# Attention kernel: second buffers for raw q, k and values, weight slabs split at other places, another order on GpSimd

**Profile.** How to read it: one execution, slowest core, us unless ns; L and a number is a source line. 1 busy time by engine, 2 the same in 40 slices (tenths; PEclk the granted TensorE clock), 3 DMA queues, 4 the chain that set the end, 5 groups by cost and what they waited for, 6 DMA issues and landing times.

```text
span 876.7 us, 15753 instructions
## 1 busy us (share of the span) xinstructions
PE 817.0 (93%) x5245; PEld 709.2 (81%) x5246; DVE 438.0 (50%) x898; ACT 382.7 (44%) x751; POOL 190.7 (22%) x208
## 2 busy tenths in 40 slices
PE   4888887899999999999999999997899999999994
PEld 3777776789899889989989988985678888888883
DVE  5677766476565555555556546587541111111110
ACT  2657756455544553453454445571242222222221
POOL 3558777421200100020020020002211111111110
PEclk9969988999999999999999999998899999999998
DMA  9988997111010000000000001220521111111110
GB/s 145 194 157 181 181 189 109 53 30 43 1 37 1 1 36 0 0 36 0 0 0 36 0 0 59 74 97 36 180 85 36 48 36 48 39 43 44 40 36 15
DMA packets 87664, 51.43 MB, mean 59 GB/s; under 512 B 63937, under 2 KB 76737, under 8 KB 87617
## 3 DMA queue, kind: packets, MB, share of 16 engines
q1 hardware_dynamic: 84496, 40.87, 22.3%
q0 software_dynamic: 3120, 9.96, 3.4%
HBM read 41.38 MB, written 9.70 MB: 58 GB/s over the span
## 4 chain that ended last, share of the span: by engine, by line
PE 78%; POOL 5%; SPq 4%; DVE 4%; DMA 3%; issue 3%; ACT 2%; DVEq 0%; POOLq 0%; ACTq 0%
PE ps L1417 8%; PE ps L1527 8%; PE ps L1529 8%; PE ps L1528 8%; PE ps L1418 7%; PE ps L1419 7%; PE ps L1380 7%; PE ps L1385 7%; PE ps L1379 7%; SPq L389 2%; DMA vdraw<-in_v_dram 2%; PE ps L1550 2%; PE ps L1434 1%; PE ps L1261 1%; POOL WA L529 1%
## 5 line engine op out<-in xcount | busy, mean ns | idle before, releaser
L729 ACT ACTIVATE Eb<-ps 128x384 f32<-128x384 f32 x96 | 47.2, 492 | 141.5 <-PE ps L1385 141.4
L1040 DVE TENSOR_SCALAR Tb<-Eb 128x384 f32<-128x384 f32 x96 | 35.4, 369 | 131.6 <-ACT Eb L729 131.6
L1379 PE MATMUL ps<-xh,WA 128*128 128x384 f32 x288 | 97.0, 337 | 0.8 <-DVE xT L944 0.8
L1380 PE MATMUL ps<-xh,WA 128*128 128x384 f32 x288 | 97.7, 339 | 0.0
L1417 PE MATMUL ps<-WA,gh 128*128 128x512 f32 x216 | 86.8, 402 | 1.3 <-DVE gl L991 1.3
L542 POOL TENSOR_TENSOR xl<-xT,xh 128x384 fp32r<-128x384 f32 x24 | 26.7, 1145 | 280.4 <-ACT xh L701 280.4
L1419 PE MATMUL ps<-WA,gl 128*128 128x512 f32 x216 | 85.4, 395 | 0.0
L1418 PE MATMUL ps<-WA,gh 128*128 128x512 f32 x216 | 85.2, 394 | 0.0
L738 ACT ACTIVATE Rb<-Tb 128x384 f32<-128x384 f32 x96 | 50.5, 526 | 60.9 <-DVE Tb L1042 60.9
L1222 DVE TENSOR_TENSOR hTl<-ps,hTh 128x1024 fp32r<-128x1024 f32 x19 | 23.3, 1225 | 96.5 <-ACT hTh L792 96.5
L1050 DVE TENSOR_TENSOR Eb<-Eb,Rb 128x384 f32<-128x384 f32 x96 | 53.7, 560 | 32.6 <-ACT Rb L740 32.6
(11 more groups left out here) (229 smaller groups left out, 1784.3 us busy)
## 6 DMA issues: line engine op xcount, KB each, us to landing
wsraw<-in_moe_w_dram SPq DMA_DIRECT2D x32, 256.0 KB, 3.7
qraw<-in_q_dram SPq DMA_DIRECT2D x32, 144.0 KB, 4.6
kraw<-in_k_dram SPq DMA_DIRECT2D x32, 144.0 KB, 4.6
vdraw<-in_v_dram SPq DMA_DIRECT2D x16, 288.0 KB
y_rows<-yrow SPq DMA_DIRECT2D x6, 768.0 KB, 3.6
vwin<-in_v_dram SPq DMA_DIRECT2D x32, 122.5 KB
Wraw<-in_moe_w_in_dram SPq DMA_DIRECT2D x12, 256.0 KB, 4.7
Wraw<-in_moe_w_out_dram SPq DMA_DIRECT2D x12, 256.0 KB, 6.2
```

The source lines that it names most:

```text
L1379: pe.matmul(dst, hi, xh[:, kk, :], start=(kk == 0), stop=False)
L1380: pe.matmul(dst, lo, xh[:, kk, :], start=False, stop=False)
```

**Old kernel.**

- time, median of 3 runs: 877.6 us (873.29 to 877.96)
- profiled execution, its own time: 878.46 us
- its span: 876.7 us
- TensorE busy: 817.0 us (93%)
- VectorE (DVE), ScalarE (ACT), GpSimd (POOL) busy: 438.0, 382.7, 190.7 us
- mean granted TensorE clock: 0.972 of full
- one ACT cast of half a slab (L670), median: 617 ns
- one POOL subtraction of half a slab (L529), median: 1272 ns
- POOL waits for raw values (L499), 0 to 225 us: 20.5 us, 9 times
- raw values' transfer within the chain of waits, 0 to 290 us: 5.8% of that stretch

**Reference program.**

```python
# attention, per head: 4 batches, 8 heads, 576 positions, 64 columns; factor 4
q_d, k_d, v_d = means over groups of 4 positions          # 144 positions
out_d = softmax(scale * q_d @ k_d.T) @ v_d                # pooled attention
out_up = np.repeat(out_d, factor, axis=2)
scores = np.where(abs(i - j) < factor, scale * q @ k.T, -1e9)
out_local = softmax(scores) @ v                           # local attention
x = (out_up + out_local)  as [2304, 512]

# FFN, 512 -> 2048 -> 512
h = x @ w_in
g = h * np.tanh(np.log1p(np.exp(h)))
y = g @ w_out

# experts: argmax of y @ w_gate + bias picks one of 8; relu(y @ w1[e]) @ w2[e], times the gate
```

**Patch.** Raw q, raw k and the raw values get two buffers each, with a semaphore per buffer, so that q and k are loaded up to two groups ahead and the values before the previous ones are summed. Ten slabs (12 before) are staged in Wraw, loaded at periods 2, 4, 6, 8, 12, 12, 13, 13, 14 and 14; the first four are split in the attention, one period (high) and two periods (low) after their load. The other twelve are split in FFN block 0, by ACT one per step from step 0 on. The last six slabs are loaded after the attention into WBraw, which has the place of WB. In a period POOL first normalises and then sums the values (the other way round before); the small tables are loaded in period 1; pooled scores of period 0 come before the turning.

```diff
@@ buffers
-        NWA = 12
+        NWA = 10
...
-        vdraw = alloc(att, "vdraw", [KD, 2, 2, FACT, D])
+        vdraw = alloc(att, "vdraw", [KD, 2, 2, 2, FACT, D])
...
-        qraw = alloc(att, "qraw", [P, NCH, ROW, 2, D])
-        kraw = alloc(att, "kraw", [P, NCH, ROW, 2, D])
+        qraw = alloc(att, "qraw", [P, 2, NCH, ROW, 2, D])
+        kraw = alloc(att, "kraw", [P, 2, NCH, ROW, 2, D])
...
+        late = ExitStack()
+        WBraw = alloc(late, "WBraw", [P, (NF - NWA) * SLAB])
+        late.close()
...
-        SLAB_HI, SLAB_LO = 1, 2
+        IN_ATT = 4
+        LOAD_SLAB = (2, 4, 6, 8, 12, 12, 13, 13, 14, 14)
+
+        def slabs_loaded(p):
+            return [j for j in range(NWA) if LOAD_SLAB[j] == p]
+
+        def slabs_hi(p):
+            return [j for j in range(IN_ATT) if LOAD_SLAB[j] + 1 == p]
+
+        def slabs_lo(p):
+            return [j for j in range(IN_ATT) if LOAD_SLAB[j] + 2 == p]
@@ SyncE: loads
-                wait(sp, turned, 6 * g - 6 + 3 * is_k + 3 if g else 0)
+                wait(sp, turned, 6 * (g - 2) + 3 * is_k + 3 if g >= 2 else 0)
...
-                wait(sp, vsum, p)
-                sp.dma_start(vdraw[:, :, :, :, :].rearrange("p h c r d -> p (h c) (r d)"), pooled_rows(p)
-                             ).then_inc(vdraw_in, 16)
...
+                wait(sp, vsum, p - 1)
+                sp.dma_start(vdraw[:, p % 2, :, :, :, :].rearrange("p h c r d -> p (h c) (r d)"), pooled_rows(p)
+                             ).then_inc(vdraw_in[p % 2], 16)
+
+            def load_slab(j):
+                s = wraw_in[j % NWIN]
+                wait(sp, w_hi, j - NWIN + 1)
+                sp.dma_start(raw_part(j, 0).rearrange("p (kk n) -> p kk n", kk=NK), win_v[:, :, ds(j * P, P)]
+                             ).then_inc(s, 16)
+                sp.dma_start(raw_part(j, 1), w_out[ds(j * P, P), :]).then_inc(s, 16)
 
             load_raw(0, 0)
             load_raw(0, 1)
+            load_raw(1, 0)
             load_pooled(0)
             load_windows(0)
-            load_small()
-            load_raw(1, 0)
             load_raw(1, 1)
             for p in range(NPAIR):
                 if p:
                     load_windows(p)
+                if p // 2 + 2 < NQUAD:
+                    load_raw(p // 2 + 2, p % 2)
                 if p + 1 < NPAIR:
                     load_pooled(p + 1)
-                if p < NWA:
-                    wait(sp, w_hi, p - 1)
-                    load_slab(p, raw_part(p, 0), raw_part(p, 1), wraw_in[p % 2])
-                if p // 2 + 2 < NQUAD:
-                    load_raw(p // 2 + 2, p % 2)
+                if p == 1:
+                    load_small()
+                for j in slabs_loaded(p):
+                    load_slab(j)
 
             sp.wait_ge(x_out, 3 * NPAIR)
             for j in range(NWA, NF):
-                sp.wait_ge(w_lo, j)
-                load_slab(j, yrow[:, 0, :], yrow[:, 1, :], wraw_in[j % 2])
+                load_slab(j)
@@ POOL
                     if e:
 
-                        pool.wait_ge(vsum, p + 1)
-                        wait(pool, w_lo, min(p - SLAB_LO + 1, NWA))
+                        wait(pool, vsum, p)
+                        wait(pool, w_lo, sum(len(slabs_lo(n)) for n in range(p)))
+                        if p == SPLIT_X + 1:
+                            pool.wait_ge(x_lo, NK)
...
             def period(p):
-                sum_v(p)
-                if 0 <= p - SLAB_LO < NWA:
-                    split_lo(p - SLAB_LO, raw_part(p - SLAB_LO, 0), raw_part(p - SLAB_LO, 1))
                 normalise_local(p)
                 normalise_pooled(p)
+                sum_v(p)
+                for j in slabs_lo(p):
+                    split_lo(j)
...
-            for j in range(NWA, NF):
-                split_lo(j, yrow[:, 0, :], yrow[:, 1, :])
+            for j in range(IN_ATT, NF):
+                split_lo(j)
@@ ACT: attention period, then FFN block
-                if 0 <= p - SLAB_HI < NWA:
-                    split_hi(p - SLAB_HI, raw_part(p - SLAB_HI, 0), raw_part(p - SLAB_HI, 1))
+                for j in slabs_hi(p):
+                    split_hi(j)
...
+                    if first_block and IN_ATT + j < NF:
+                        split_hi(IN_ATT + j)
                     act.wait_ge(t_done, c + 1)
...
-                    if first_block and j % 3 == 2 and NWA + j // 3 < NF:
-                        late_slab_hi(NWA + j // 3)
...
-                if isinstance(i, int) and i == 0:
-                    act.wait_ge(w_lo, NF)
@@ TensorE: attention period
+                if p == 0:
+                    pooled_scores(p)
                 if t:
                     next_turn(*t, 0)
-                if p < NPAIR:
+                if 0 < p < NPAIR:
                     pooled_scores(p)
```

More of the change, by code:

```diff
@@ L227, in raw_part @@
         def raw_part(j, which):
-            return Wraw[:, ds(j * SLAB + (which * 2 + 1) * DM, DM)]
+            t, jj = (Wraw, j) if j < NWA else (WBraw, j - NWA)
+            return t[:, ds(jj * SLAB + (which * 2 + 1) * DM, DM)]
         def e_part(slab, which, part):
@@ L249, in build @@
         small_in = sem("small_in")
-        raw_in = [sem("q_in"), sem("k_in")]
+        raw_in = [[sem("q_in0"), sem("q_in1")], [sem("k_in0"), sem("k_in1")]]
         vwin_in = [sem("vwin_in0"), sem("vwin_in1")]
-        vdraw_in = sem("vdraw_in")
-        wraw_in = [sem("wraw_in0"), sem("wraw_in1")]
+        vdraw_in = [sem("vdraw_in0"), sem("vdraw_in1")]
+        NWIN = 8
+        wraw_in = [sem("wraw_in%d" % n) for n in range(NWIN)]
         w_hi = sem("w_hi")
@@ L385, in load_raw @@
                 raw, src = (kraw, k) if is_k else (qraw, q)
-                wait(sp, turned, 6 * g - 6 + 3 * is_k + 3 if g else 0)
+                wait(sp, turned, 6 * (g - 2) + 3 * is_k + 3 if g >= 2 else 0)
                 for s in range(2):
                     for h in range(2):
-                        sp.dma_start(raw[s * D:(s + 1) * D, :, :, h, :].rearrange("p c r d -> p (c r) d"),
-                                     rows_of(src, g, s, h)).then_inc(raw_in[is_k], 16)
+                        sp.dma_start(raw[s * D:(s + 1) * D, g % 2, :, :, h, :].rearrange("p c r d -> p (c r) d"),
+                                     rows_of(src, g, s, h)).then_inc(raw_in[is_k][g % 2], 16)
             def load_windows(p):
@@ L399, in load_pooled @@
             def load_pooled(p):
-                wait(sp, vsum, p)
-                sp.dma_start(vdraw[:, :, :, :, :].rearrange("p h c r d -> p (h c) (r d)"), pooled_rows(p)
-                             ).then_inc(vdraw_in, 16)
-            def load_slab(j, dst_in, dst_out, s):
-                sp.dma_start(dst_in.rearrange("p (kk n) -> p kk n", kk=NK), win_v[:, :, ds(j * P, P)]).then_inc(s, 16)
-                sp.dma_start(dst_out, w_out[ds(j * P, P), :]).then_inc(s, 16)
+                wait(sp, vsum, p - 1)
[7 more added lines that the diff above has]
+                sp.dma_start(raw_part(j, 1), w_out[ds(j * P, P), :]).then_inc(s, 16)
             load_raw(0, 0)
             load_raw(0, 1)
+            load_raw(1, 0)
             load_pooled(0)
             load_windows(0)
-            load_small()
-            load_raw(1, 0)
             load_raw(1, 1)
@@ L495, in sum_v @@
             def sum_v(p):
-                pool.wait_ge(vdraw_in, 16 * p + 16)
+                pool.wait_ge(vdraw_in[p % 2], 16 * (p // 2) + 16)
                 wait(pool, pv, 3 * p - 5)
-                rows = vdraw[:, :, :, :, :].rearrange("p h c r d -> p (h c) r d")
+                rows = vdraw[:, p % 2, :, :, :, :].rearrange("p h c r d -> p (h c) r d")
                 pool.tensor_tensor(rows[:, :, 0:2, :], rows[:, :, 0:2, :], rows[:, :, 2:4, :], ALU.add
@@ L524, in normalise_pooled, with split_lo @@
                                    ).then_inc(pool_normed, 1)
-            def split_lo(j, src_in, src_out):
+            def split_lo(j):
                 pool.wait_ge(w_hi, j + 1)
-                for which, src in enumerate((src_in, src_out)):
-                    last = pool.tensor_tensor(w_part(j, which, 1), src, w_part(j, which, 0).bitcast(F32), ALU.subtract)
+                for which in range(2):
+                    last = pool.tensor_tensor(w_part(j, which, 1), raw_part(j, which), w_part(j, which, 0).bitcast(F32), ALU.subtract)
                 last.then_inc(w_lo, 1)
             def period(p):
-                sum_v(p)
-                if 0 <= p - SLAB_LO < NWA:
-                    split_lo(p - SLAB_LO, raw_part(p - SLAB_LO, 0), raw_part(p - SLAB_LO, 1))
                 normalise_local(p)
                 normalise_pooled(p)
+                sum_v(p)
+                for j in slabs_lo(p):
+                    split_lo(j)
             def x_part_lo(i):
@@ L665, in copy_od, with split_hi @@
                 act.mul(od[:, p % 2, :], bank(POOL_BANK, SD), 1.0 / FACT).then_inc(od_out, 1)
[L667 to L670, removed]
+            def split_hi(j):
```

(11 more changed lines are left out.)

**Estimate beforehand.** The prediction took the transfer queue to bound the attention stage: 16 us from eight periods without a slab, plus 3 us from buffers and POOL order, minus 3 us for crowded slabs, gave 16 us, so 861 us, range 854 to 868.

**Outcome.** New time over old: 0.988, so faster.

The kernel with the change takes 868.2 us (median of 4 runs, 864.36 to 871.3), the kernel before in the same measurement 877.8 us (median of 4). The ratio is 0.988, 95% interval 0.984 to 0.992: faster by 1.2%, 9.6 us. The forecast was 861 us with a range of 854 to 868; the median lies 0.2 us above that range's upper end. The direction was right, the size was 9.6 us where 16 us were forecast.

A forecast was written before the change was run, and what follows sets the result against it.

The forecast's parts named there:

- late loads bound the attention: Attention stage, the first 163 us: the transfer queue was claimed to bound it, at 173 GB/s between 60 and 145 us.
- the queue was busy all the time: Attention, 60 to 145 us: loads were said to keep the sixteen engines busy throughout, at 173 GB/s.
- The rival that fewer bytes buy nothing: Attention loads: 256-byte packets cost a fixed time, so little is gained; part of the slower case, near 885 us, chance 0.02.
- the first term, 16 us for periods without a slab: Attention: eight q or k periods without a slab take 8.0 instead of 10.0 us, 2.0 us less each, 16 us.
- TensorE's pace as 7.5 us: Attention: TensorE could turn a q or k period over in 7.5 us, as from 138.20 to 145.66 us.
- The terms for periods 12 to 15: Attention's end: second value buffer and POOL normalising first win 3 us; six slabs in periods 12 to 14 cost 2 to 3.
- The late splits were charged with nothing: FFN block 0: each split adds 1.2 us of ACT and 2.5 us of POOL per 4.2 us step, both free; no cost.
- The rival that was named on the slow side: FFN block 0: twelve splits each delay gate work by 1.2 us, 15 us lost; part of the slower case, chance 0.02.

**Why the prediction was right in direction and too large.**

**The main cause of the 9.6 us is where the slabs are loaded, together with the second buffers that let q and k be loaded early.** The first product of FFN block 0, which marks the end of the attention's scores, came at 150.28 us instead of 162.98. With the new buffers, the new order of POOL and the new places of the splits all kept, and only the loads of ten slabs moved back into periods 0 to 9, it came at 159.15 us, and the kernel took 877.1 us, the time of the kernel before (ratio 0.998, 0.996 to 1.000). With the splits moved back as well it came at 160.10 us (one trace each): the splits' own time on ACT and POOL, and ACT's waits for slabs that have not landed, add about 1 us. The place of the loads is not enough by itself. With the slabs where the change puts them, but the waits of one buffer for q, k and values and POOL's old order, the first FFN product came at 167.00 us; with the second buffer of q and k given back it came at 153.03 us. In this order of the queue the gain needs both.

**That late loads bound the attention of the kernel before is right; that the queue was busy all the time is not.** A run moved DVE's bias tables in the kernel before from behind period 2 to behind period 14, and so took 7.1 us out of periods 3 and 4. At period 5 it was 6.9 us ahead, at period 14 it was 3.4 us behind, with 25.1 us of waits for raw values instead of 15.0, and the time rose to 887.2 us (6.2 us of the rise came in the last two periods, where the tables now stood). But the forecast read a queue that never rests from the queue's share of 100.4% between 60 and 145 us, which is a sum of packets' times. From 64 to 66 us the share was 0.09, at 25 GB/s, because SyncE was held for 3.6 us until q's buffer was free. The rival that fewer bytes buy nothing is answered by the run with only the slab loads moved back: the same slabs in the early periods cost 8.9 us.

**The step that failed is the size of the first term, 16 us for periods without a slab; it measured about 8.** The forecast set 10.0 us for a period with a slab, by bytes over the mean rate, and 8.0 us for one without. From the start of period 2 to that of period 12 the kernel before took 92.6 us, 9.3 per period, and the kernel after 84.7 us, 8.5 per period: 0.8 us less in each of ten, where the forecast had 2.0 less in eight.

**Behind this is a wrong reading of the floor.** The forecast took TensorE's pace as 7.5 us from the one period from 138.20 to 145.66 us. That was a period that turns k. One that turns q takes 8.55 us in both kernels, and in none of the eight traces of this case did one of them (periods 2 to 12) take less than 8.54 us. An undisturbed pair so takes 16.0 us, 8.0 per period, with or without slabs. Why q takes longer is argued from rows, not tested: two half copies of q per turn by ACT (0.96 us together) stand where k has one of 0.48 us, and the next products wait for copies behind them. Once the transfers are in time, as they are in the kernel after (no wait for a transfer between 60 and 145 us), the chain through the engines sets the time, and "fewer bytes, so much less time" ends there.

**The terms for periods 12 to 15 were forecast as 3 us won and 3 lost; 3.8 us were won, and not by what was credited.** Six slabs crowded into three periods cost nothing that the waits show: these periods took 8.55, 8.95 and 6.92 us, and no engine waited for a transfer. The two last periods fell from 17.3 to 13.8 us, as forecast. The forecast gave the credit to the second value buffer and to POOL normalising first. With both taken back these two periods took 12.7 us, so the late values of period 14 are gone without them too, and that the number came out is luck. POOL's new order looks to cost there: period 14 took 6.9 us in the four traces that have it with the new buffers, and 6.3 us in the two that have the old one with the slabs in their new places. In the earlier periods the two did help: without them period 12 began 5.4 us later, and over the whole attention they are worth 2.75 us.

**The late splits were charged with nothing; they cost 2.4 us.** ACT and POOL had the time, as forecast. What the forecast missed is that DVE slows while POOL splits. From the first FFN product to the output products of step 1 the kernel after takes 20.06 us, the kernel before 17.63. With ten slabs loaded and split in the attention again it took 17.65 us; with only their loads moved back, and the splits late, 20.04. With the kernel after's splits on POOL held until two steps were through, and ACT's casts where they were, it took 17.65 us, and the gate's DVE operation Tb<-Eb,Tb took 0.56 us instead of 1.69. The chain from gate to output products is bare in the first two steps; later TensorE has work in hand, and the same slow DVE operations cost little (at the output products of step 10 the kernel after has lost 3.0 us instead of 2.4). The rival that was named on the slow side, that ACT's casts delay the gate work, is not what happened; its neighbour on POOL is, and its price was 2.4 us, not 15.

The sum of what was measured: 12.7 us won in the attention, 2.4 us lost at the start of block 0, 10.3 us; the spans differ by 10.1 and the medians by 9.6.

**Not settled.** The kernel before with nothing but its slab loads moved was not run, so what the place of the slabs, and what the q and k buffers, would be worth in the old order of the queue is open. The change had put the q and k loads ahead of the values; that is why the kernel with all look-ahead taken back took 885.3 us, more than before. How far the values' look-ahead and POOL's order each carry their 2.75 us was not run apart either.

**What to carry to other kernels.**

Where one queue carries the inputs of a pipelined stage and also bulk data that is needed only afterwards, give the inputs a second buffer and move the bulk data to where the inputs run out, before anything in the engines is trimmed: a stall removed in the engines of a stage that late loads bound can come back as a wait. Take the floor of a stage from every kind of period in it, not from the shortest one, and expect the gain to end at that floor. Work that goes to POOL "in the gaps" slows DVE, and that costs most where TensorE has nothing in hand, as in the first steps of a stage. Holding it back until these are through cured them here, but the work that had piled up then cost more in the next steps; letting it out in single pieces was not tried.

**What the runs showed of the hardware that was not expected.**

**DVE beside POOL.** The gate's DVE operations work on 128x384 float32. Tb<-Eb,Tb took 0.56 us alone and 1.69 us when it started 0.02 us behind a POOL subtraction, gl<-Eb,gh 0.55 and 1.63, and Tb<-Eb 0.35 and 1.45. Eb<-Tb,ps, with one input in PSUM, stayed at a mean of 0.55 us in both kernels. POOL paid too: its pair of subtractions took 2.86 to 3.03 us beside this work and 2.5 us in the attention. The Trainium skill, page "SBUF — State Buffer", section "Who interferes with whom", states that the two engines share one port pair under an exclusive lock, that a DVE instruction with two SBUF inputs contends with a GpSimd instruction that reads SBUF, and that one with a single SBUF input contends only in a two-port mode. The rows with two SBUF inputs and the one with an input in PSUM agree; Tb<-Eb has a single SBUF input and was slowed, which fits if it ran in a two-port mode, and no row shows the mode. With the slabs loaded and split in the attention, a DVE operation of the bias tables on 18 columns took 3.14 us where it takes 0.69 us without POOL's split beside it. It began 0.06 us behind one POOL instruction and ended only about when two further ones had ended, as if it had lost more than one turn.

**The clock behind a stall.** In the kernel before TensorE had nothing to do from 110 to 111 us. The granted clock fell to 0.50, which is the 1.2 GHz level, and was back at full only after 117 us (stretch and its length in us; PE, PEld, DVE, ACT and POOL busy, with instructions; granted clock, DMA share, GB/s):

```profile
110.00:111.00 1.00, 0.00 (x0) 0.00 (x0) 0.70 (x2) 0.00 (x0) 0.86 (x2) 0.60 0.99 216
111.00:112.00 1.00, 0.50 (x4) 0.50 (x5) 0.04 (x1) 0.00 (x0) 0.45 (x1) 0.50 1.18 200
...
116.00:117.00 1.00, 1.00 (x13) 0.88 (x10) 0.97 (x3) 0.59 (x2) 1.00 (x2) 0.50 1.26 179
117.00:118.00 1.00, 1.00 (x10) 1.00 (x11) 0.96 (x3) 0.68 (x2) 1.00 (x2) 0.99 1.14 150
```

So a stall is paid twice: that period 10 took 12.3 us instead of 8.55. It also fell where only a short stall stands. The kernel after, in an odd period that took 9.0 us instead of 7.46:

```profile
75.00:76.00 1.00, 0.24 (x11) 0.11 (x6) 0.72 (x2) 0.98 (x3) 0.94 (x2) 1.00 1.26 196
...
79.00:80.00 1.00, 1.00 (x7) 1.00 (x6) 0.76 (x2) 0.70 (x2) 0.92 (x2) 0.50 1.04 188
80.00:81.00 1.00, 1.00 (x6) 1.00 (x5) 0.15 (x1) 0.86 (x3) 1.00 (x2) 0.50 1.03 191
```

TensorE had waited for 0.76 us of the microsecond from 75 to 76, for ACT's copy of turned probabilities, and was full from 72 to 75 and from 76 to 78 us. Three periods of the kernel after (7, 9 and 13) lost 1.3 to 1.5 us each in this way, at a clock of 0.81 over the period. It isn't bound to these periods: in the kernel with POOL's late splits held, whose attention is the same, periods 7 and 13 took 7.46 us, and period 9 8.97 us at 0.81 and period 4 10.81 us at 0.68, and the first FFN product came within 0.3 us all the same (150.02 us). What picks the periods, no run tells.
